# Retention attention with routed experts on one core: chunk 0's product before chunk 1's scores, masks without the constants, decay tables computed on ScalarE, gate columns loaded before chunk 3

## What was changed

Chunk 0's product goes ahead of chunk 1's scores on TensorE. The mask is loaded in two halves with a semaphore each, and VectorE's casts of two small tables move from the start to tile 2. Only chunk 1's table of q is loaded; ScalarE computes the other four, each from the one before. The gate columns are loaded before chunk 3 and no longer after it, tile 1's logits leave TensorE, and the order of ScalarE's last sums is changed.

```diff
-        GATE_ON_PE = (0, 1, NT - 1)
+        GATE_ON_PE = (0, NT - 1)
...
             load_qk(0)
-            e.dma_start(mask[:], c_mask.rearrange("p (a b) -> p a b", a=2)).then_inc(ld_mask, 16)
+            for half in range(2):
+                e.dma_start(mask[:, half], c_mask.rearrange("p (a b) -> p a b", a=2)[:, half]).then_inc(ld_mask[half], 16)
+            load_kv(0)
+            e.dma_start(ktab[:], c_ktab.rearrange("p (a b) -> p a b", a=NCH)).then_inc(ld_ktab, 16)
+            load_qk(1)
             e.dma_start(small[:], c_small).then_inc(ld_const, 16)
-            load_kv(0)
-            e.dma_start(ktab[:], c_ktab.rearrange("p (a b) -> p a b", a=NCH)).then_inc(ld_const, 16)
-            e.dma_start(gate_rows[:], gate).then_inc(ld_const, 16)
-            load_qk(1)
-            w.wait_ge(ld_mask, 16)
-            load_qtab(1)
+            w.wait_ge(ld_mask[1], 16)
+            e.dma_start(qtab[:, 1], c_qtab.rearrange("p (c a b) -> p c a b", c=NCH, a=NPAIR)[:, 1]).then_inc(ld_qtab, 16)
             load_kv(1)
             w.wait_ge(ld_kv[0], 16)
             load_qk(2)
-            load_qtab(2)
+            e.dma_start(gate_rows[:], gate).then_inc(ld_rows, 16)
             w.wait_ge(ld_qk[1], 16)
             load_kv(2)
             w.wait_ge(ld_kv[1], 16)
+            e.dma_start(gate_cols[:].rearrange("p e d -> p (e d)"), gate_c.partition_broadcast(P)).then_inc(ld_gate, 16)
...
                     load_kv(n + RING - 1)
-                    if n + RING - 1 < NCH:
-                        load_qtab(n + RING - 1)
...
-                if n == 0:
-                    e.dma_start(gate_cols[:].rearrange("p e d -> p (e d)"), gate_c.partition_broadcast(P)).then_inc(ld_gate, 16)
...
-            keep_busy(30, Y_BANKS[2])
+            keep_busy(36, Y_BANKS[2])
             for n in range(NT + 3):
-                if n < NT:
-                    scores(n)
-                    if n < 2:
-                        keep_busy(20, Y_BANKS[2])
-                if 1 <= n <= NT:
-                    outputs(n - 1)
+                if n == 1:
+
+                    keep_busy(40, Y_BANKS[2])
+                    y_product(0)
+                    scores(1)
+                    with_state(0)
+                else:
+                    if n < NT:
+                        scores(n)
+                    if 1 <= n <= NT:
+                        y_product(n - 1)
+                        with_state(n - 1)
...
+            def next_table(c):
+
+                if c == 2:
+                    w.wait_ge(ld_qtab, 16)
+                    w.wait_ge(ld_const, 16)
+                else:
+                    w.wait_ge(qtab_made, NPAIR * (c - 2))
+                for a in range(NPAIR):
+                    e.activation(qtab[:, c, a, :], qtab[:, c - 1, a, :], ACT.Copy,
+                                 scale=per_chunk[:, a:a + 1]).then_inc(qtab_made, 1)
...
             for n in range(NT + 3):
                 if 1 <= n <= NT:
                     keep_rows(n - 1)
+                if 1 <= n <= NCH - 2:
+                    next_table(n + 1)
...
                     if m == NT - 1:
-                        w.wait_ge(ld_const, 48)
+
+                        keep_dots(m - 1)
                         e.mul(minus[:], ident, -1.0).then_inc(negated, 1)
                         keep_high(0)
                         keep_high(1)
-                elif 2 <= n < NT + 2:
...
+                elif 0 <= m < NT - 2:
+                    keep_dots(m)
...
             e.memset(ones[:], 1.0).then_inc(ones_set, 1)
-            w.wait_ge(ld_const, 48)
-            e.tensor_copy(before[:], small[:, at["before"][0]:at["before"][1]])
-            e.tensor_copy(lane[:], small[:, at["lane"][0]:at["lane"][1]]).then_inc(tabs_set, 1)
...
                     w.wait_ge(scored, n + 1)
-                    w.wait_ge(ld_mask, 16)
                     if n >= 2:
                         w.wait_ge(y_ready, n - 1)
                     for half in range(2):
+                        w.wait_ge(ld_mask[half], 16)
                         e.tensor_tensor(score[:, n % 2, half, :], psum[:, S_BANK + 2 * (n % 2) + half, :], mask[:, half, :],
                                         ALU.mult).then_inc(masked, 1)
+                if n == 2:
+                    w.wait_ge(ld_const, 16)
+                    e.tensor_copy(before[:], small[:, at["before"][0]:at["before"][1]])
+                    e.tensor_copy(lane[:], small[:, at["lane"][0]:at["lane"][1]]).then_inc(tabs_set, 1)
...
-                        w.wait_ge(ld_qtab[c], 16)
+                        if c == 1:
+                            w.wait_ge(ld_qtab, 16)
+                        else:
+                            w.wait_ge(qtab_made, NPAIR * (c - 1))
                         e.tensor_tensor(qdec[:, n % 2], qT, qtab[:, c], ALU.mult).then_inc(decayed, 1)
...
-                        w.wait_ge(ld_const, 48)
+                        w.wait_ge(ld_ktab, 16)
```

More of the change, by code:

```diff
@@ L47, in tables @@
     n_tile = B * n_chunk
+    per_chunk = np.repeat(gamma ** P, Dh).reshape(n_pair, 2 * Dh).T
     small = {
+        "per_chunk": per_chunk,
         "ident": np.eye(P),
@@ L169, in build @@
         assert X_RING == RING - 1
-        GATE_ON_PE = (0, 1, NT - 1)
-        ld_mask = sem("ld_mask")
+        GATE_ON_PE = (0, NT - 1)
+        ld_mask = [sem(f"ld_mask{i}") for i in range(2)]
+        ld_ktab = sem("ld_ktab")
         ld_const = sem("ld_const")
+        ld_rows = sem("ld_rows")
         ld_gate = sem("ld_gate")
-        ld_qtab = [sem(f"ld_qtab{c}") for c in range(NCH)]
+        ld_qtab = sem("ld_qtab")
         ld_qk = [sem(f"ld_qk{i}") for i in range(RING)]
@@ L187, in build @@
         state_clear = sem("state_clear")
+        qtab_made = sem("qtab_made")
         decayed = sem("decayed")
@@ L249, in build @@
         ident = small[:, at["ident"][0]:at["ident"][1]]
+        per_chunk = small[:, at["per_chunk"][0]:at["per_chunk"][1]]
         prefer = small[:, at["prefer"][0]:at["prefer"][1]]
@@ L498, in load_kv @@
                 e.dma_start(chunk[:, n % RING, CH // 2:CH], qkv[n, :, CH // 2:CH]).then_inc(ld_kv[n % RING], 16)
-            def load_qtab(c):
-                e.dma_start(qtab[:, c], c_qtab.rearrange("p (c a b) -> p c a b", c=NCH, a=NPAIR)[:, c]).then_inc(ld_qtab[c], 16)
             load_qk(0)
-            e.dma_start(mask[:], c_mask.rearrange("p (a b) -> p a b", a=2)).then_inc(ld_mask, 16)
-            e.dma_start(small[:], c_small).then_inc(ld_const, 16)
-            load_kv(0)
-            e.dma_start(ktab[:], c_ktab.rearrange("p (a b) -> p a b", a=NCH)).then_inc(ld_const, 16)
-            e.dma_start(gate_rows[:], gate).then_inc(ld_const, 16)
-            load_qk(1)
-            w.wait_ge(ld_mask, 16)
-            load_qtab(1)
+            for half in range(2):
[3 more added lines that the diff above has]
+            load_qk(1)
+            e.dma_start(small[:], c_small).then_inc(ld_const, 16)
+            w.wait_ge(ld_mask[1], 16)
+            e.dma_start(qtab[:, 1], c_qtab.rearrange("p (c a b) -> p c a b", c=NCH, a=NPAIR)[:, 1]).then_inc(ld_qtab, 16)
             load_kv(1)
@@ L581, in scores, with y_product @@
                 mm.then_inc(scored, 1)
-            def outputs(n):
+            def y_product(n):
                 c = n % NCH
@@ L595, in outputs, with with_state @@
                                   start=h == 0, stop=c == 0 and h == H - 1, skip_group_check=True)
+                if c == 0:
+                    mm.then_inc(y_ready, 1)
+            def with_state(n):
+                c = n % NCH
+                _, _, _, v = attention_parts(n)
+                y_bank = Y_BANKS[n % 3]
                 if c > 0:
@@ L601, in outputs @@
                                       start=False, stop=a == NPAIR - 1, skip_group_check=True)
-                mm.then_inc(y_ready, 1)
+                    mm.then_inc(y_ready, 1)
                 if c < NCH - 1:
@@ L623, in gate_product @@
                 w.wait_ge(rowT_kept, gates_upto(n))
+                w.wait_ge(ld_rows, 16)
                 for k in range(KD):
@@ L847, in keep_low, with keep_dots @@
                 e.copy(kept_half(m)[2], psum[:, kept_bank(m), :]).then_inc(kept_split, 1)
-            dots = 0
+            def next_table(c):
[7 more added lines that the diff above has]
+                                 scale=per_chunk[:, a:a + 1]).then_inc(qtab_made, 1)
+            made_dots = [0]
+            def keep_dots(m):
+                n_dve = E - pool_experts(m)
+                for x in range(n_dve, E):
+                    i = (x - n_dve) % 2
+                    made_dots[0] += 1
+                    w.wait_ge(products, made_dots[0])
+                    e.activation(product[:, i], product[:, i], ACT.Copy, accum_out=logits[:, x, m:m + 1]).then_inc(act_dots, 1)
             for n in range(NT + 3):
```

## The computation

```python
# q, k, v: (4, 8, 768, 64)
gamma = 1.0 - 2.0 ** (-5.0 - np.arange(H, dtype=np.float32))
for t in range(S):
    state = gamma[None, :, None, None] * state + np.einsum('bhd,bhe->bhde', k[:, :, t], v[:, :, t])
    y[:, :, t] = scale * np.einsum('bhd,bhde->bhe', q[:, :, t], state)
...
x = np.ascontiguousarray(attn_out.transpose(0, 2, 1, 3)).reshape(B * S, H * D)
logits = x @ w_gate          # (3072, 512) @ (512, 8)
...                          # greedy routing, 8 experts of 384 tokens
out[mask] = np.maximum(x[mask] @ w1[e], 0.0) @ w2[e]
...
h = x @ w_in
g = np.maximum(h, 0.0) + np.log1p(np.exp(-np.abs(h)))
return g @ w_out
```

## Where the time went without the edit

| | us |
|---|---|
| median of 3 runs | 1033.71 (1031.06 to 1035.8) |
| profiled execution, its own time | 1034.13 |
| its span | 1032.2 |
| TensorE busy | 1005.1 (97%) |
| VectorE busy | 732.0 (71%) |
| ScalarE busy | 517.2 (50%) |
| GpSimd busy | 159.2 (15%) |

### Its profile

The page is one execution under the profiler, slowest core; times in us unless marked ns, Lnnn a source line. Parts: engine busy times, 40 slices in busy tenths (PEclk is TensorE's granted clock), DMA queues, the critical chain, the costliest instruction groups (busy, mean ns, idle before and its releaser), DMA issues.

```text
span 1032.2 us, 17048 instructions
## 1 busy us (share of the span) xinstructions
PE 1005.1 (97%) x6145; PEld 902.7 (87%) x6145; DVE 732.0 (71%) x2509; ACT 517.2 (50%) x1052; POOL 159.2 (15%) x146
## 2 busy tenths in 40 slices
PE   8999888899999999999999999999999999999997
PEld 7999744788889889988998889988998999989996
DVE  2899978877788778877887788778877643454321
ACT  1466645435463546354635463546354635453543
POOL 3799901000010002000200010001000110011001
PEclk9999989999999999999999999999999999999999
DMA  9888624510142014201330133013301340033000
GB/s 343 316 284 279 229 83 143 194 42 1 68 148 71 1 62 139 87 1 62 124 103 1 62 119 106 1 62 98 129 1 62 100 161 26 1 112 113 1 1 31
DMA packets 30276, 102.31 MB, mean 99 GB/s; under 512 B 3952, under 2 KB 4080, under 8 KB 30064
## 3 DMA queue, kind: packets, MB, share of 16 engines
q1 hardware_dynamic: 26352, 88.63, 25.8%
q0 software_dynamic: 3840, 12.59, 3.8%
HBM read 88.62 MB, written 12.58 MB: 98 GB/s over the span
## 4 chain that ended last, share of the span: by engine, by line
PE 83%; POOL 8%; DVE 4%; DMA 2%; issue 2%; ACT 1%; SPq 0%; POOLq 0%; DVEq 0%
PE psum L731 26%; PE psum L733 25%; PE psum L732 25%; POOL product L1299 4%; POOL kdec L1289 1%; POOL qdec L1285 1%; PE psum L593 1%; PE psum L662 1%; DMA rows_io<-x_rows,tok 1%; PE psum L724 1%; PE psum L579 1%; DVE hits L1019 1%; DMA chunk<-qkv 1%; PE psum L651 1%; PE psum L705 0%
## 5 line engine op out<-in xcount | busy, mean ns | idle before, releaser
L1231 DVE SCALAR_TENSOR_TENSOR soft<-psum,soft 128x384 f32<-128x384 f32 x128 | 71.1, 556 | 129.4 <-ACT soft L912 128.8
L731 PE MATMUL psum<-mT_hi,kept 128*128 128x384 f32 x416 | 145.5, 350 | 0.0
L733 PE MATMUL psum<-mT_hi,kept 128*128 128x384 f32 x416 | 140.1, 337 | 0.0
L732 PE MATMUL psum<-mT_lo,kept 128*128 128x384 f32 x416 | 139.9, 336 | 0.0
L908 ACT ACTIVATE soft<-psum 128x384 f32<-128x384 f32 x128 | 63.0, 492 | 133.1 <-PE psum L733 133.1
L733 PE MATMUL psum<-kept,a_lo 128*128 128x512 f32 x312 | 123.6, 396 | 0.0
L732 PE MATMUL psum<-kept,a_hi 128*128 128x512 f32 x312 | 123.1, 395 | 0.0
L731 PE MATMUL psum<-kept,a_hi 128*128 128x512 f32 x312 | 122.0, 391 | 0.0
L1312 POOL DMA_INDIRECT rows_io<-x_rows,tok x24 | 25.2, 1050 | 577.0 <-DVE tok L1197 572.1
L918 ACT CAST a_hi<-soft 128x384 fp32r<-128x384 f32 x128 | 65.7, 513 | 92.7 <-DVE soft L1231 92.7
L731 PE MATMUL psum<-xT_hi,wa_hi 128*128 128x384 f32 x256 | 89.8, 351 | 0.4 <-DVE xT_lo L1204 0.4
(11 more groups left out here) (159 smaller groups left out, 2270.8 us busy)
## 6 DMA issues: line engine op xcount, KB each, us to landing
w_raw<-w_expert SPq DMA_DIRECT2D x64, 512.0 KB, 3.6
chunk<-qkv SPq DMA_DIRECT2D x48, 512.0 KB, 6.0
w_raw<-w_mlp SPq DMA_DIRECT2D x37, 512.0 KB, 3.5
x_rows<-row SPq DMA_DIRECT2D x24, 256.0 KB, 2.9
gate_cols<-gate_c SPq DMA_DIRECT2D x1, 2048.0 KB, 10.7
qtab<-c_qtab SPq DMA_DIRECT2D x5, 256.0 KB, 7.0
mask<-c_mask SPq DMA_DIRECT2D x1, 512.0 KB, 5.2
rows_io<-x_rows,tok POOLq DMA_INDIRECT x24, 3.5
```

The lines of the kernel that those rows point to most:

```text
L731: e.matmul(o, lh, rh, start=start, stop=False, skip_group_check=True)
L732: e.matmul(o, lh, rl, start=False, stop=False, skip_group_check=True)
L733: return e.matmul(o, ll, rh, start=False, stop=stop, skip_group_check=True)
L1231: e.scalar_tensor_tensor(out=q, in0=psum[:, work_bank(("step", s)), 0:CAP], scalar=0.0, in1=q, op0=ALU.max, op1=ALU.add).then_inc(soft_don ...
```

## Measured

New time over old: 1.0047, so close to no change.

| | before | changed |
|---|---|---|
| median of 17 runs, us | 1033.71 | 1038.22 |
| lowest to highest, us | 1031.06 to 1042.67 | 1032.81 to 1043.78 |
| span of the profiled execution, us | 1032.2 | 1035.7 |
| TensorE busy, us | 1005.1 | 1005.8 |
| GpSimd busy, us | 159.2 | 161.2 |

The ratio to before is 1.0047, 95% interval 1.0027 to 1.0067: slower by about 4.5 us. The eight changed runs above 1040 us all have a mean granted clock of 0.981 to 0.985, the other nine 0.986 to 0.989; where in the execution those eight lost clock is not shown.

The account below looks back on a forecast made before the run. Attention was taken as bound by TensorE's wait for constants, then the copy queue, then GpSimd's products from 44 us; 1.5 (chunk 3) plus 1.3 (tile 1) plus some 0.5 (tables) gave about 3.3 us gain: 1030.4 us, range 1026.0 to 1034.5.

Parts of the forecast that it names:

- the arrival of chunk 3: Copy queue: chunk 3 lands at 20 to 21 us, where its scores started at 21.80; gains 1.5 us.
- the 6.3 us that I had reckoned for the gate columns: Copy queue: 2,048 KB of gate columns moved ahead of chunk 3 need 6.3 us at 335 GB/s.
- the granted clock: TensorE: waiting for chunk 3 lowers its clock and eats the early start; named only for the slower case, about 1036 us.
- the way to the other side: Lower TensorE clock plus GpSimd paying two added products in full: about 1036 us, 1039 at worst; slower by over 0.5%: 0.09.
- GpSimd's pace carries what TensorE hands over: From the handover to GpSimd to the routing: the gain of about 3.3 us is carried unchanged.
- tile 1's two products on GpSimd: Two added GpSimd products, 2.48 us together, fall before GpSimd is the limit, so they are not charged.
- nothing for the reordered sums at the end: End of the stage: reordered dots gain nothing, as they queue behind the copy of the turned row.
- the tables: Four 256 KB tables leave the copy queue, and GpSimd's 5.29 us wait for the fifth; counted as some 0.5 us gain.
- the early start: TensorE: chunk 0's product starts at about 9 us instead of 13.17, 4 us earlier, over half waited away at chunk 3.
- the 1.3 us booked for tile 1's transposes and product: TensorE loses tile 1's gate transposes and product, which go to VectorE and GpSimd: about 1.3 us gained.

## Review

### Why the prediction was wrong

The forecast was 1030.4 us, a gain of 3.3; measured were 1038.22 us, a loss of 4.5, above the range of 1026.0 to 1034.5.

**The main cause is the place of the gate columns in the copy queue.** Two runs show it from both sides. The changed kernel with only these 2 MB put back behind chunk 3 took 1032.79 us (ratio to before 0.9989, interval 0.9962 to 1.0017); the kernel before with only these 2 MB moved ahead of chunk 3 took 1039.4 us (1.0048, 1.0032 to 1.0064), as much slower as the whole change. In the traces the first half of chunk 3, which its scores need, landed at 17.7 us before and at 16.9 with the columns put back, but at 23.9 in the changed kernel and at 23.5 with only the columns moved.

**The step that failed first: the arrival of chunk 3.** I had put it at 20 to 21 us, from the bytes and the mean rate of the queue (the prediction does not write this out), and booked a gain of 1.5 us. Its scores came at 23.96 us, 2.16 us later than before: a term wrong by 3.7 us. That half of chunk 3 and the copies ahead of it come to 6,674 KB or 6.83 MB; at 335 GB/s that is 20.4 us. But by 24 us the queue had moved 8.22 MB: copies issued later were served along with it, and bytes over rate came out 3.5 us too early. The Trainium skill's page "DMA: Bandwidth & Descriptors", section "Queues, rings and completion order", says that completion is not first in, first out for one issuing engine. The trace does not show that much: the copies around chunk 3 landed in the order of their issue (its first half at 23.9 us, its second at 25.2), and only the 1.4 MB of later copies already moved are seen. The trace before held the better start for the sum: there this copy, issued at 11.70 us, landed at 17.7, and the 6.3 us that I had reckoned for the gate columns make it 24.0.

**The step left out of the sum: the granted clock.** I named it only as the way to the other side, at 1036 us to 1039; the other half of that way, that GpSimd pays tile 1's two products in full, did not come. TensorE sat idle for 5.38 us ahead of chunk 3, and then the granted clock was 0.50 from 24 to 32 us, that is 1.2 GHz in place of 2.4. Tile 3 took 10.28 us from its scores to the next tile's, against 6.15 before: 4.1 us, about twice the late arrival itself. The two together are the 6.29 us by which tile 4 was late. With filler matmuls in that wait, tile 3 ran at full clock and took 5.66 us. The page "TensorE: Matmul & The Clock Gate" of the Trainium skill, section "HAM oscillation — how this bites in real kernels", tells of this pattern of idle gaps and throttled matmuls; the trace agrees with the pattern.

**Right: GpSimd's pace carries what TensorE hands over.** 6.58 us at the handover were 5.92 us at the logits. I had meant this for a gain. From tile 6's scores on TensorE to GpSimd's last four products it took 84.81 us before (38.39 to 123.20) and 84.82 in the changed kernel (44.54 to 129.36), and 84.78 to 84.82 in the five experiments. So whatever the change costs or gains up to there had happened by the time TensorE came to tile 6.

**Right: tile 1's two products on GpSimd cost nothing.** They were not tried alone, but the five kernels that have them show the same 84.8 us as the two that do not, and up to 47 us TensorE waited for GpSimd in none of the seven traces. **Not quite right: nothing for the reordered sums at the end.** From the end of GpSimd's products to the logits it took 3.46 us with the old order (two kernels), 3.18 in the changed kernel and 2.72 to 3.18 in the other four with the new one: a gain of 0.3 to 0.7 us, read from the traces.

**Wrong, but without weight: the tables.** I counted 0.5 us for a wait of 5.29 us that the change would take away. It became 7.14 us, for ScalarE, but the 84.8 us are the same with tables loaded and with tables computed, so GpSimd makes these waits up. On TensorE the tables did cost something: in the changed kernel tile 3's product waited 0.53 us for ScalarE, which copied tile 0's logits only behind a table. With the tables made one tile earlier (and the gate columns late) the kernel took 1033.53 us, no gain; in that trace the clock fell behind a wait for chunk 4.

**Half right: the early start.** I laid chunk 0's late product to VectorE's casts. In the trace before, what stood ahead of it on TensorE was chunk 1's scores, which waited 2.28 us for their copy until 9.80 us, and 20 filler matmuls; the changed order takes these scores and their wait out of its way, and what the casts add was not tried alone. The product did start 4.1 us earlier. That brought TensorE to chunk 2 ahead of its copy. With the gate columns late it waited 1.34 us there, and the clock fell to 0.50 for tile 2: chunk 3's scores came at 22.58 us, later than before. With 30 filler matmuls in that wait the clock stayed at 1.00, the scores came at 20.12 us, and the kernel took 1031.26 us (0.9982, 0.9968 to 0.9996). In that trace the 1.5 us that I had booked for chunk 3 are there (its scores start 1.6 us earlier than before). Of the 1.3 us booked for tile 1's transposes and product, which leave TensorE, 0.35 were left at tile 5's scores, since TensorE now waited 0.74 us for chunk 4. So the rest of the change with these fillers is worth about 1.8 us, 0.4 to 3.3 by the interval; without them it is 0.7 us by the medians, which the interval does not tell from nothing.

What stays open: how much of the 4.5 us in the median is the clock and how much the arrival. The run with fillers in the wait for chunk 3 (1037.05 us, 1.0026, interval 1.0003 to 1.0049) did not separate them, because in its profiled execution the clock had fallen at chunk 2 already, and the fillers held chunk 3's scores up to 27.41 us, where they start at 23.96 us without fillers. Its ten times give a hint: the four with a mean granted clock of 0.992 or 0.993 are 1033.8 to 1034.5 us, the six at 0.986 to 0.989 are 1037.0 to 1040.9, while six of the kernel before at 0.992 or 0.993 are 1030.4 to 1033.3. That would leave some 2 us to the arrival and the larger part to the clock, but only one of the ten was traced.

### What to carry to other kernels

In a stretch where the copy queue is full, the order of the copies is the schedule: a transfer moved ahead delays the next one by about its bytes over the rate (here by 5.8 and 7.0 us, reckoned 6.3), counted from the landing that the trace shows and not from the bytes ahead. An earlier start of the engine that consumes the copies is worth only what the copies allow, and a wait that it opens on TensorE can be paid twice, as idle time and as matmuls at half clock behind it; so a forecast should price the clock with every new wait, or cover the wait with fillers. Where the fillers stand matters as much: those that still run when the copy has landed are a delay, here of up to 4.2 us (23.2 to 27.41).

### What the runs showed of the hardware

Behind short waits of TensorE the granted clock fell: 1.34 us for chunk 2 were followed by 0.57 and 0.50 from 16 to 22 us, with the engine busy all the time. But not every time: in another run 1.43 us at the same place were followed by full clock, and there 0.99 us for chunk 4 came ahead of 0.53 from 30 to 35 us. And the waits themselves differ between executions. In the five traced kernels with the new order at the start, the copies up to chunk 2's first half are the same, yet it landed at 13.1 us in the changed kernel and at 13.8 to 14.3 in the other four; TensorE waited 0.2 us for it in the first, 1.34 to 1.76 in three of the others, and in the fourth fillers covered the wait.
